# Splitting the value weights in the first gated turn, and mixing the last channel tile at slot 32

**Trace summary.** How to read it: one execution, slowest core, us unless ns; L and a number is a source line. 1 busy time by engine, 2 the same in 40 slices (tenths; PEclk the granted TensorE clock), 3 DMA queues, 4 the chain that set the end, 5 groups by cost and what they waited for, 6 DMA issues and landing times.

```text
span 917.9 us, 16480 instructions
## 1 busy us (share of the span) xinstructions
PE 874.0 (95%) x5797; PEld 769.5 (84%) x5797; DVE 506.4 (55%) x1193; ACT 378.8 (41%) x950; POOL 397.7 (43%) x684
## 2 busy tenths in 40 slices
PE   5877789999999999999999999999999999999998
PEld 4766578998889988998899997888888888888898
DVE  3566657878868788777866754124322522342232
ACT  2567656566665575656734442111111112111111
POOL 4378986766867769677655606300000000000000
PEclk9999889999999999999999999999999999999999
DMA  4652212141231310413013114100110020010010
GB/s 103 196 157 65 66 40 54 33 97 40 60 84 27 92 52 27 101 38 86 1 61 140 46 58 158 52 0 1 46 52 1 24 75 1 1 47 1 1 46 24
DMA packets 79968, 51.74 MB, mean 56 GB/s; under 512 B 60240, under 2 KB 69072, under 8 KB 79888
## 3 DMA queue, kind: packets, MB, share of 16 engines
q1 hardware_dynamic: 79888, 50.70, 18.9%
HBM read 41.17 MB, written 9.51 MB: 55 GB/s over the span
## 4 chain that ended last, share of the span: by engine, by line
PE 75%; issue 8%; POOL 7%; DVE 4%; ACT 3%; DMA 1%; SPq 1%; DVEq 0%; POOLq 0%; ACTq 0%
PE psum L174 58%; PE psum L783 5%; PE psum L739 4%; PE psum L754 3%; POOL sq L662 2%; POOL v_hl L584 2%; ACT z L971 2%; PE psum L720 2%; DVE p_t L1175 1%; POOL z L598 1%; PE psum L764 1%; POOL k_lo L666 1%; PE psum L850 1%; DVE z L1157 1%; PE psum L875 1%
## 5 line engine op out<-in xcount | busy, mean ns | idle before, releaser
L1315 DVE SCALAR_TENSOR_TENSOR hid_lo<-psum,hid_hi 128x512 fp32r<-128x512 f32 (+1 forms) x60 | 38.3, 638 | 154.5 <-ACT hid_hi L1082 154.5
L1082 ACT ACTIVATE hid_hi<-psum 128x512 fp32r<-128x512 f32 (+1 forms) x60 | 33.4, 557 | 201.3 <-PE psum L174 201.3
L598 POOL TENSOR_SCALAR z<-cum_k,cum_qp 128x128 f32<-128x128 f32 (+4 forms) x160 | 92.9, 589 | 39.8 <-DMA cum_k<-cum_scratch 32.5
L971 ACT ACTIVATE z<-z,z_min 128x128 f32<-128x128 f32 (+4 forms) x160 | 95.4, 598 | 35.7 <-DVE z_min L1157 35.4
L174 PE MATMUL psum<-u_hi,c_hi 128*128 128x512 f32 (+1 forms) x240 | 90.3, 376 | 0.0
L174 PE MATMUL psum<-hid_hi,c_hi 128*128 128x512 f32 (+1 forms) x240 | 90.0, 375 | 0.0
L174 PE MATMUL psum<-hid_hi,c_lo 128*128 128x512 f32 (+1 forms) x240 | 88.6, 369 | 0.0
L174 PE MATMUL psum<-u_hi,c_lo 128*128 128x512 f32 (+1 forms) x240 | 88.6, 369 | 0.0
L174 PE MATMUL psum<-hid_lo,c_hi 128*128 128x512 f32 (+1 forms) x240 | 88.6, 369 | 0.0
L174 PE MATMUL psum<-u_lo,c_hi 128*128 128x512 f32 (+1 forms) x240 | 88.5, 369 | 0.0
L1157 DVE CUSTOM_DVE_ANT_0 z<-psum,z 128x128 f32<-128x128 f32 (+4 forms) x160 | 70.7, 478 | 24.8 <-PE psum L739 17.0
(11 more groups left out here) (131 smaller groups left out, 2170.1 us busy)
## 6 DMA issues: line engine op xcount, KB each, us to landing
cum_k<-cum_scratch SPq DMA_DIRECT2D x32, 288.0 KB, 3.7
q_raw<-in_q SPq DMA_DIRECT2D x32, 144.0 KB, 2.7
k_raw<-in_k SPq DMA_DIRECT2D x32, 144.0 KB, 3.0
mixed_scratch<-gate SPq DMA_DIRECT2D x32, 144.0 KB, 1.7
x_t<-mixed_scratch SPq DMA_DIRECT2D x8, 576.0 KB, 4.5
out<-o_sb SPq DMA_DIRECT2D x18, 256.0 KB, 2.0
v_raw<-in_v SPq DMA_DIRECT2D x32, 128.0 KB, 2.4
c_raw<-in_moe_w_ch SPq DMA_DIRECT2D x4, 768.0 KB, 6.5
```

The costliest lines, as they stand in the source:

```text
L598: done = nc.gpsimd.tensor_scalar(z_view(h, i), cum_k[0:r, h, 0:n], -1.0, cum_qp[0:r, i, h:h + 1], ALU.mult, ALU.add)
L971: nc.scalar.activation(w, w, ACT.Exp, bias=z_min[0:SIZE[i], h, i:i + 1], scale=-1.0, accum_out=z_sum[0:SIZE[i], p % 2, i, h:h + 1]).then_i ...
L1082: nc.scalar.activation(hid[f % 3][0][:, 0, 0:WIDTH[j]], s_bank[f % 2][:, 0:WIDTH[j]], ACT.Relu)\
L1315: nc.vector.scalar_tensor_tensor(lo, s_bank[f % 2][:, 0:WIDTH[j]], 0.0, hi.bitcast(F32), ALU.max, ALU.subtract).then_inc(hid_lo, 1)
```

**Starting point.**

| | before |
|---|---|
| median of 3 runs | 921.35 us |
| profiled execution | 919.9 us, span 917.9 us |
| TensorE (PE) busy | 874.0 us, 95% |
| VectorE (DVE) busy | 506.4 us, 55% |
| ScalarE (ACT) busy | 378.8 us, 41% |
| GpSimd (POOL) busy | 397.7 us, 43% |
| chain that ended last | PE 75%, issue 8%, POOL 7%, DVE 4%, ACT 3% |

**Task.**

```python
def _attn_ref(q, k, v, s):            # 4 x 8 heads, 576 positions, 64 wide
    scores = scale * q @ k.T
    cum = cumsum(maximum(s, 0))
    scores = where(causal, -1e9, scores + minimum(-(cum[:, None] - cum[None, :]), 0))
    return (softmax(scores) @ v)

def _moe_ref(x, mu_k, mu_r, w_k, w_v, w_r):   # x: 4 x 576 x 512
    x_prev = shift(x, 1)
    xk = mu_k * x + (1 - mu_k) * x_prev
    xr = mu_r * x + (1 - mu_r) * x_prev
    k = maximum(xk @ w_k, 0)                  # 1024 wide
    v = k * k @ w_v                           # w_v: the value weights
    r = 1 / (1 + exp(-(xr @ w_r)))
    return r * v

def _moe2_ref(x, w_tok1, w_tok2, w_ch1, w_ch2):
    u = x + (maximum(x.T @ w_tok1, 0) @ w_tok2).T
    return u + maximum(u @ w_ch1, 0) @ w_ch2
```

**Patch.** Two tables are edited. The two mixes of channel tile 3 (for `xr` and for `xk`) move from slots 34 and 36 to slot 32, and with them their steps on GpSimd and ScalarE. The eight splits of the value weights move from slots 26 to 36 to slots 35 to 42 on ScalarE (36 to 43 on GpSimd). No operation is added or taken away.

```diff
-FIRST_MIX = [10, 16, 19, 19, 24, 26, 34, 36]
+FIRST_MIX = [10, 16, 19, 19, 24, 26, 32, 32]
...
-SPLIT_SLOTS = [8, 11, 15, 17, 18, 23, 24, 25, 26, 29, 30, 31, 32, 34, 35, 36]
+SPLIT_SLOTS = [8, 11, 15, 17, 18, 23, 24, 25, 35, 36, 37, 38, 39, 40, 41, 42]
```

**Outcome.** Change in run time: +0.44%.

The changed kernel takes 925.29 us, the median of 12 runs (920.81 to 928.0), where the kernel before takes 921.29 us in its 12 runs: a ratio of 1.0044, 95% interval 1.0025 to 1.0062. It is slower by 4.0 us. The profiled execution took 922.2 us with a span of 920.2 us, near the lower end of its runs: the eight executions above 923 us had a mean granted clock of 0.981 to 0.986 where the other four had 0.990 to 0.992, so the trace shows 2.3 us of the loss, and what the lower clock added in the eight is in no trace.

A forecast was written before the change was run, and what follows sets the result against it. TensorE, held up by GpSimd early in turn 0, bounds later turns: 2.77 us wait less 0.5, plus up to 3.4 of clock, a little under 6; less 1 to 2 of new waits, some 4.5 us gained: 916.8 us, range 912.5 to 920.5.

The forecast's parts named there:

- the old stop goes: Slot 36, start of turn 0: TensorE's 2.77 us wait for the last mixed tile's low part disappears.
- what the old stop was worth: Slot 36 and the stretch behind it: wait and lower clock together give back a little under 6 us.
- the clock's term: Behind slot 36, 130 to 140 us: if the clock stays up, ten microseconds at 0.66 give back up to 3.4 us.
- the two mixes would cost perhaps 0.5 us: VectorE behind slot 32: two mixes of 0.51 us delay attention work, taking perhaps 0.5 us off the gain.
- the old order of GpSimd: Before slot 36: GpSimd's 1.27 us value split first waits 1.06 us for VectorE's mix, making the low part late.
- TensorE may wait 1 to 2 us through its two banks: Slots 36 to 43: eight splits, 10.2 us of GpSimd, mostly fit, but late squares may hold TensorE 1 to 2 us.
- The other side: GpSimd falls about 8 us behind before slot 47, with a second clock drop: 925 us; slower by over 0.3% given 0.08.

**Why the prediction was wrong.**

The prediction was 916.8 us, faster by 4.5 us; the kernel became slower by 4.0 us. The cause is two new stops of TensorE in place of the old one, 2.03 us at slot 33 and 2.03 and 0.63 us at slots 44 and 45, and each needs only a change of order to shrink to 0.7 us or less. With both undone, the kernel with the mixes early and all eight splits in the first turn took 918.5 us (0.9986 of the kernel before) where the change took 925.3 us (1.0044).

**Right: the old stop goes.** The prediction said that TensorE would no longer wait 2.77 us at slot 36 for the last mixed tile, and it does not. With the mixes moved alone and the splits left where they were, the kernel took 917.0 us, 0.33% less than before. The value split that GpSimd had in front was about half of that wait: with the splits moved alone, 1.34 of the 2.77 us stayed.

**Mis-sized: what the old stop was worth.** The prediction counted 2.3 us of wait and up to 3.4 us of lower clock, a little under 6 us. Those 0.33% are 3.0 us, and by the interval 1.2 to 4.9 us. TensorE there still stood 0.67 us for the delayed attention piece and 0.45 us at slot 37, and its clock still fell once, to 0.86 on average over 120 to 130 us. What failed here is the size of the clock's term: the drop of one trace was taken whole as a gain, and in the kernel without the stop another drop was there.

**Failed: that the two mixes would cost perhaps 0.5 us.** The prediction took 0.5 us off the gain, for the delay that two mixes of 0.51 us each make on VectorE. They took 2.31 us together and TensorE stood 2.03 us at slot 33. GpSimd ran the low part of `v` at the same time. With GpSimd held until the mixes were done they took 0.94 us, the stop shrank to 0.67 us, and the time fell from 925.3 to 922.4 us (1.0044 to 1.0013); with the splits spread otherwise, the same wait took it from 921.2 to 918.5 us. So this collision costs 1.8 to 2.9 us by the two pairs of ratios; each ratio is known to about 1.6 us either way, so the size is rough. In the trace the stop itself shrank by 1.4 us. The rest may be clock: in two other kernels with the same stop (2.02 and 2.04 us) the clock fell to 0.50 behind it, in the changed kernel's trace it did not, and what it did in that kernel's slower executions was not traced. The Trainium skill ("SBUF — State Buffer", section "Who interferes with whom") says that a VectorE instruction with two inputs from SBUF contends with a GpSimd instruction that reads SBUF; the mix has two such inputs, and the changed kernel's trace agrees (1.82 us for the slower mix instead of 0.51 us).

The prediction read the old order of GpSimd as pure cost: a split ahead of which it waited for VectorE's mix. That wait was also what kept GpSimd off VectorE during the mix. In the kernel with the mixes moved alone, GpSimd's split waited 0.91 us for both mixes and the low part of `v` came after it; once the splits had left these slots, nothing held GpSimd. This is one reason why the two halves of the change give -0.33% and +0.21% alone and +0.44% together. The other is that moving the splits alone already shortened the old stop from 2.77 to 1.34 us, so that part of the gain is in both halves.

**Failed: "TensorE may wait 1 to 2 us through its two banks" in the hidden products.** The prediction added up GpSimd's work, found that most of it fits, and allowed for squares that run late. A stop of about that length came, 2.03 and 0.63 us, but by another way than the banks of the hidden products, and the sum had no lower clock behind it. In GpSimd's slots 41 to 43 the splits stand between squares, a bias block and both parts of `v`. The fourth square came 2.5 us late, counted from slot 38; VectorE, which works through its list in order, waited 1.88 us for it, and its subtraction then took 1.51 us beside GpSimd's next split instead of 0.45 us. Attention's bank-emptying piece stood behind that subtraction, so TensorE stopped for 2.03 and 0.63 us. The granted clock then fell to 0.50 over 160 to 164 us, the lower level of 1.2 GHz: twelve matmuls of attention (`values`) took 3.25 us where they took 1.85 us before. With the same eight splits in slots 33 to 39 and 43 this stop was 0.17 us and the time 921.2 us instead of 925.3 us; with GpSimd held for the mixes as well, 918.5 instead of 922.4 us. So what costs 2.5 to 3.6 us, by the two pairs of ratios, again a rough size, is the placing of the splits in these slots, and not their amount, which is the same in all four kernels.

Added up: 3.0 us are gained by the early mixes, and 7 us are lost by adding the moved splits (from 0.9967 to 1.0044), of which the two stops account for about 5.3 us (1.0044 less 0.9986). What is left, 0.9967 against 0.9986, is within the intervals of the two and stays open.

**The other side.** The strongest case against was GpSimd falling behind before slot 47, with a second clock drop and 925 us. The time is right and the late GpSimd and the clock drop are there, but the prediction had it 8 us late and gave a slower outcome 0.08, and it did not count the stop at slot 33, so that its 925 us agree is in part luck. A delay of 2.5 us of one square, at a place where VectorE's order passes it on, was enough for the second stop. Only with the last three splits put at slots 44 to 46 of GpSimd did the value products themselves wait, 2.42 us, and that kernel took 927.6 us.

**What to carry to other kernels.**

Before work is moved off an engine, look at what its waits did besides costing time: the wait inside GpSimd's split was also the only thing that kept its other work from running beside VectorE's mixes. When work is moved into a busy stretch, a sum of busy time against slack says little; ask for each instruction that now comes later which engine takes it next, what stands behind it in that engine's order, and what it will run beside. A gain read from a clock drop in one trace should be counted in part: behind the same stop of 2.0 us at slot 33 the clock fell in two of the traces here and stayed up in the third.

**What the runs showed of the hardware that was not expected.**

VectorE instructions grew by more than a microsecond beside GpSimd: the slower mix from 0.51 to 1.82 us, the subtraction `k_lo` from 0.45 to 1.51 us, and a `tensor_scalar` with a single input from 0.42 us before to this, while GpSimd went from the low part of `v` to a split:

```profile
157.39 1.99 DVE L1243 TENSOR_SCALAR gate<-gate 128x288 f32<-128x288 f32 x1
...
157.88 1.27 POOL L681 TENSOR_TENSOR wv_lo<-wv_raw,wv_hi 128x512 fp32r<-128x512 f32 x1
```

The mix was held longer than any one of the GpSimd instructions beside it: 1.3 us more than alone, where the two large ones of the low part of `v` took 0.72 us each. GpSimd went without a gap from a `tensor_scalar` (118.14 to 118.64 us), which was under way when the mix started, into these.

Two stops of TensorE of the same length had different sequels in one execution: behind the 2.03 us at slot 33 the granted clock stayed at 1.00 over 120 to 132 us, and behind the 2.03 us at slot 44, which 0.63 us more followed, it was 0.69 and then 0.50. Nor does the same stop always have the same sequel: with the splits in slots 33 to 39 and 43, the 2.04 us at slot 33 were followed by 0.50 over 126 to 128 us, and with the mixes moved alone the clock was 0.50 over 120 to 122 us behind a stop of only 0.67 us. No run here tells what made the difference.
